# Attention transposes two steps and value products three steps behind the scores, with x roundings on GpSimd

### What is the reference?

```python
# attention: B=2, H=8, S=768, D=64; global keys: first 8; local band: 96 keys back
scores = q @ k.T / sqrt(D) - slope[h] * dist        # masked outside the band and the global keys
a = exp(scores - max);  a = a / (a.sum(-1) + 1e-9)
x = (a @ v)                                          # -> [1536, 512]
# mixture of 4 experts, all of them for each token
p = probs / (probs.sum(-1) + 1e-9)
x = sum_e p[:, e] * (relu(x @ w1[e]) @ w2[e])        # w1 512x1024, w2 1024x512
# SoLU layer
h = x @ w_in;  s = h * softmax(h);  out = (layernorm(s) * g_ln) @ w_out
```

### What was edited?

Transposes of exponentials run two steps behind the scores and value products three; the ring of exponentials (`neg_s`) has three steps instead of two. To make room, the second `pT` buffer shares memory with `w2s1`, so the second w2 split waits for the last value products and stands behind the last x sums. Everything that hangs on the value products (normalisation, transposing a pair, the x sums) moves one step later against the scores, and the loop is followed by one more step of drain. Two waits that another one covers are left out. For the first three periods the rounding of the four x sums moves from ScalarE to GpSimd; the last period keeps it on ScalarE.

```diff
-        neg_s = sb(att, "neg_s", [P, 2 * STEP_TILES, 2 * P], side="right")
-        pT = [sb(att, f"pT{i}", [P, 2, 4 * P], side="right") for i in range(2)]
+        neg_s = sb(att, "neg_s", [P, 3 * STEP_TILES, 2 * P], side="right")
+        pT = [sb(att, "pT0", [P, 2, 4 * P], side="right"), pT1]
...
-            return (STEP_TILES * b + 2 * m + e) % (2 * STEP_TILES)
+            return (STEP_TILES * (b % BL) + 2 * m + e) % (3 * STEP_TILES)
...
             def x_lo(j):
 
                 pool.wait_ge(xs_sum, START + 6 * j + 6)
+                pool.sem_inc(pool_waited, 1)
+                if j < OUTER - 1:
+                    for i in (5, 6, 4, 2):
+                        nc.gpsimd.tensor_copy(xs[:, j, 1, i], xs_sum_sb[:, j, 0, i]).then_inc(xs_cast, 1)
                 for n, i in enumerate((5, 6, 4, 2)):
-                    pool.wait_ge(xs_hi, START + 7 * j + 3 + n + 1)
+                    if j < OUTER - 1:
+                        pool.wait_ge(xs_cast, 4 * j + n + 1)
+                    else:
+                        pool.wait_ge(x_last, n + 1)
...
                 x_lo(OUTER - 2)
+                x_lo(OUTER - 1)
+                pool.wait_ge(values_done, START + UL * OUTER)
                 split_w2(1, 1)
...
             def turn_free(j, b):
 
                 for e in range(2):
-                    wait_copied(pe, *before(j, b, 1), e)
+                    if e or isinstance(j, int) or copied_by_dve(b - 1, 1):
+                        wait_copied(pe, *before(j, b, 1), e)
...
# TensorE, attention_step(j, b)
-                if b % STEPS_PAIR == 1 and begun(j, b - 2):
+                if b % STEPS_PAIR == 2 and begun(j, b - 3):
                     uneven_step(j, b)
                     return
-                if begun(j, b - 1):
-                    turn_free(j, b - 1)
+                if begun(j, b - 2):
+                    turn_free(j, b - 2)
                 for r in range(2):
-                    if begun(j, b - 1):
+                    if begun(j, b - 2):
...
-                    if begun(j, b - 2):
-                        for k in range(blocks_to_weigh(b - 2)):
-                            weigh_half(r, r, j, b - 2, 0, k)
-                            weigh_half(r, 1 - r, j, b - 2, 1, k)
-                    if b % STEPS_PAIR == STEPS_PAIR - 1 and begun(j, b - STEPS_PAIR):
+                    if begun(j, b - 3):
+                        for k in range(blocks_to_weigh(b - 3)):
+                            weigh_half(r, r, j, b - 3, 0, k)
+                            weigh_half(r, 1 - r, j, b - 3, 1, k)
+                    if b % STEPS_PAIR == 0 and begun(j, -1):
                         for k in range(3):
-                            turn_pair_half(r, r, j, b // STEPS_PAIR - 1, 0, k)
-                            turn_pair_half(r, 1 - r, j, b // STEPS_PAIR - 1, 1, k)
+                            turn_pair_half(r, r, j - 1, b // STEPS_PAIR, 0, k)
+                            turn_pair_half(r, 1 - r, j - 1, b // STEPS_PAIR, 1, k)
...
# TensorE, behind the loop
+                turn(OUTER, -2)
+                values(OUTER, -3)
+                turn_pair(OUTER - 1, 0)
+                turn(OUTER, -1)
                 values(OUTER, -2)
-                turn(OUTER, -1)
...
# ScalarE, attention_step(j, b)
-                if b == 0 and begun(j, -1):
+                if b == 1 and begun(j, -1):
                     even_turned(j - 1)
-                if b == STEPS_PAIR and begun(j, -1):
+                if b == STEPS_PAIR + 1 and begun(j, -1):
                     odd_turned(j - 1)
                 for t, i, e, m in tiles(b, j):
                     exps(j, b, t, i, e, m)
-                    if e == 1 and begun(j, b - 1) and not first_copy(j, b - 1, m):
-                        copy_pT(j, b - 1, m)
-                if b == 4 and begun(j, -1):
-                    sum_hi(j - 1, 5)
-                    sum_hi(j - 1, 6)
-                if b == 5 and begun(j, -1):
-                    sum_hi(j - 1, 4)
-                    sum_hi(j - 1, 2)
+                    if e == 1 and begun(j, b - 2) and not first_copy(j, b - 2, m):
+                        copy_pT(j, b - 2, m)
...
# VectorE, attention_step(j, b)
-                if b % STEPS_PAIR == STEPS_PAIR - 1 and begun(j, b - STEPS_PAIR):
-                    normalise(j, b // STEPS_PAIR - 1)
+                if b % STEPS_PAIR == 0 and begun(j, -1):
+                    normalise(j - 1, b // STEPS_PAIR)
                 if not (isinstance(j, int) and j == 0 and b < 2):
                     for t, i, e, m in tiles(b):
                         add_bias(j, b, t, i, e, m)
-                if first_copy(j, b - 1, 1):
+                if first_copy(j, b - 2, 1):
                     copy_first_pT()
-                elif begun(j, b - 1):
-                    copy_pT(j, b - 1, 1)
-                if b == 0 and begun(j, -1):
+                elif begun(j, b - 2):
+                    copy_pT(j, b - 2, 1)
+                if b == 1 and begun(j, -1):
                     even_sums(j - 1, halves[0])
-                if b == STEPS_PAIR and begun(j, -1):
+                if b == STEPS_PAIR + 1 and begun(j, -1):
                     odd_rest(j - 1, whole)
-                if b == STEPS_PAIR + 1 and begun(j, -1):
+                if b == STEPS_PAIR + 2 and begun(j, -1):
                     odd_sums(j - 1, *halves)
```

More of the change, by code:

```diff
@@ L133, in attention_experts_solu_kernel @@
         ws1, ws1_sum = two_ways(base, "ws1", [P, 2, SETS, 2, P])
+        with ExitStack() as same:
+            pT1 = sb(same, "pT1", [P, 2, 4 * P])
         w2s1 = sb(base, "w2s1", [P, 2, 2, DM], F32R)
@@ L370, in attention_experts_solu_kernel @@
         xs_lo = sem("xs_lo")
+        xs_cast = sem("xs_cast")
+        x_last = sem("x_last")
         g_iota = sem("g_iota")
@@ L765, in _ @@
                 split_w2(1, 1)
-                for j in range(OUTER - 1):
+                for j in range(OUTER):
                     x_lo(j)
-            x_lo(OUTER - 1)
             with pool.Fori(1, GROUPS // 2) as a:
@@ L948, in values @@
                                               pT[c % 2][:, e, (2 * m + half) * P:(2 * m + half + 1) * P],
-                                              v_sb[:, p, m, at, :], start=False, stop=(half == 1 and e == 1 and b == -1))
+                                              v_sb[:, p, m, at, :], start=(b == -3 and i == 0), stop=(half == 1 and e == 1 and b == -1))
                     mm.then_inc(values_done, 1)
@@ L954, in turn_pair @@
                 pe.wait_ge(normed, START + PAIRS * j + q + 1)
-                pe.wait_ge(xs_sum, START + 6 * j + 4 * q)
+                pe.wait_ge(xs_sum, START + 6 * j + 2 * q)
                 for i in range(QB):
@@ L1016, in weigh_waits @@
                 for e in range(2):
-                    wait_copied(pe, *before(j, b, 0), e)
+                    if e or isinstance(j, int) or copied_by_dve(b, 1):
+                        wait_copied(pe, *before(j, b, 0), e)
             def weigh_half(r, half, j, b, m, k):
@@ L1057, in uneven_step @@
             def uneven_step(j, b):
-                t, w = b - 1, b - 2
+                t, w = b - 2, b - 3
                 turn_free(j, t)
@@ L1084, in attention_step @@
                     scores(j, b)
-                if b % STEPS_PAIR == 1 and begun(j, b - 2):
+                if b % STEPS_PAIR == 2 and begun(j, b - 3):
                     uneven_step(j, b)
                     return
-                if begun(j, b - 1):
-                    turn_free(j, b - 1)
+                if begun(j, b - 2):
+                    turn_free(j, b - 2)
                 for r in range(2):
-                    if begun(j, b - 1):
+                    if begun(j, b - 2):
                         if r:
-                            first_round_turned(j, b - 1)
+                            first_round_turned(j, b - 2)
                         for k in range(4):
[L1095 to L1099, removed]
-                    if begun(j, b - 2):
-                        for k in range(blocks_to_weigh(b - 2)):
-                            weigh_half(r, r, j, b - 2, 0, k)
-                            weigh_half(r, 1 - r, j, b - 2, 1, k)
-                    if b % STEPS_PAIR == STEPS_PAIR - 1 and begun(j, b - STEPS_PAIR):
+                            if r and k < blocks_to_turn(b - 2, 0):
+                                turn_half(1, 1, j, b - 2, 0, k)
+                            turn_half(r, 1 - r, j, b - 2, 1, k)
+                            if not r and k < blocks_to_turn(b - 2, 0):
+                                turn_half(0, 0, j, b - 2, 0, k)
+                    if begun(j, b - 3):
[3 more added lines that the diff above has]
+                    if b % STEPS_PAIR == 0 and begun(j, -1):
                         for k in range(3):
-                            turn_pair_half(r, r, j, b // STEPS_PAIR - 1, 0, k)
-                            turn_pair_half(r, 1 - r, j, b // STEPS_PAIR - 1, 1, k)
```

(27 more changed lines are left out.)

### Where does the old version spend its time?

The page is one execution under the profiler, slowest core; times in us unless marked ns, Lnnn a source line. Parts: engine busy times, 40 slices in busy tenths (PEclk is TensorE's granted clock), DMA queues, the critical chain, the costliest instruction groups (busy, mean ns, idle before and its releaser), DMA issues.

```text
span 732.2 us, 13750 instructions
## 1 busy us (share of the span) xinstructions
PE 723.5 (99%) x4522; PEld 646.1 (88%) x4522; DVE 515.1 (70%) x1029; ACT 224.9 (31%) x421; POOL 350.7 (48%) x395
## 2 busy tenths in 40 slices
PE   8999999999999999999999999999999999999998
PEld 7888899899988899988999888999889888888887
DVE  5787688766667766767767677676677658767772
ACT  5778732111111111211111111112124465433332
POOL 4558545526154272533625345262529986432400
DMA  7844300100110101100001100000033000000001
GB/s 218 257 121 136 107 32 3 56 30 30 56 30 29 29 29 32 54 29 29 29 29 57 29 29 29 29 29 0 0 115 115 1 0 15 15 30 29 15 30 44
DMA packets 38229, 36.15 MB, mean 49 GB/s; under 512 B 14512, under 2 KB 31152, under 8 KB 38192
## 3 DMA queue, kind: packets, MB, share of 16 engines
q1 hardware_dynamic: 36448, 33.46, 15.0%
q10 hardware_dynamic: 1744, 2.23, 0.9%
HBM read 32.54 MB, written 3.15 MB: 49 GB/s over the span
## 4 chain that ended last, share of the span: by engine, by line
PE 96%; DVE 2%; issue 1%; DMA 0%; ACT 0%; POOL 0%; DVEq 0%; ACTq 0%
PE y_ps L900 36%; PE p_ps L880 32%; PE o_ps L1032 5%; PE out_ps L1295 3%; PE out_ps L1294 3%; PE out_ps L1293 3%; PE up_ps L1265 3%; PE up_ps L1263 3%; PE up_ps L1264 3%; PE s_ps L918 2%; PE lnT_ps L1278 1%; PE pT_ps L1001 1%; DVE x_pair L1810 1%; PE xr_ps L1178 1%; PE o_ps L947 1%
## 5 line engine op out<-in xcount | busy, mean ns | idle before, releaser
L900 PE MATMUL y_ps<-w2s,hs 128*128 128x512 f32 x1140 | 265.4, 390 | 0.0
L900 PEld LDWEIGHTS y_ps<-w2s,hs 128*128 128x128 f32 x1140 | 213.4, 188 | 43.4 <-issue 0.3
L880 PE MATMUL p_ps<-xs,ws 128*128 128x384 f32 x1344 | 240.1, 335 | 0.0
L880 PEld LDWEIGHTS p_ps<-xs,ws 128*128 128x128 f32 x1344 | 234.5, 188 | 2.6
L1762 DVE SCALAR_TENSOR_TENSOR acc<-y_ps,pr,acc 128x512 f32<-128x512 f32 x178 | 132.6, 748 | 64.0 <-PE y_ps L900 60.1
L1375 ACT ACTIVATE hs<-hs_sum 128x384 fp32r<-128x384 f32 x128 | 67.2, 525 | 148.1 <-DVE hs_sum L1727 82.0
L1746 DVE SCALAR_TENSOR_TENSOR hs<-hs_sum,hs 128x384 fp32r<-128x384 f32 x128 | 96.7, 756 | 19.7 <-ACT hs L1375 19.5
L686 POOL CAST w2s<-raw_sum 128x1024 fp32r<-128x1024 f32 x16 | 16.6, 1040 | 172.7 <-PE y_ps L900 172.7
L1370 ACT ACTIVATE kept<-p_ps 128x384 f32<-128x384 f32 x32 | 15.8, 492 | 232.0 <-PE p_ps L880 232.0
L1032 PE MATMUL o_ps<-v_sb,pT 64*128 64x65 f32 x640 | 45.5, 276 | 3.4 <-DVE x_pair L1810 3.4
L1388 ACT ACTIVATE neg_s<-neg_s,row 128x256 f32<-128x256 f32 (+1 forms) x96 | 42.0, 483 | 20.4 <-DVE row L1784 20.2
(11 more groups left out here) (219 smaller groups left out, 1020.2 us busy)
## 6 DMA issues: line engine op xcount, KB each, us to landing
raw_sum<-in_w SPq DMA_DIRECT2D x28, 512.0 KB, 3.5
qk<-in_qkW SPq DMA_DIRECT2D x16, 256.0 KB, 3.4
qk<-in_qkW SPq DMA_DIRECT2D x31, 128.0 KB, 3.5
v_sb<-in_v SPq DMA_DIRECT2D x16, 192.0 KB, 3.0
out<-o_sb SPq DMA_DIRECT2D x11, 256.0 KB, 2.0
raw_sum<-in_w ACTq DMA_DIRECT2D x4, 512.0 KB, 6.3
raw_sum<-in_w_in SPq DMA_DIRECT2D x1, 2048.0 KB, 7.8
wout_lo_a_sum<-in_w_out SPq DMA_DIRECT2D x1, 1792.0 KB, 7.5
```

What stands on the lines that cost most here:

```text
L880: mm = nc.tensor.matmul(bank, ws[slot][:, w, part, kk, :], xs[:, 2 * bt + kk, x, part, :], start=(kk == 0 and w == 1 and x == 1), stop=(kk ...
L900: mm = nc.tensor.matmul(mixed_at(s, t), hs[ring][:, h, b, tok], w2s[slot][:, w, f, :], start=(f == 0 and h == 1 and w == 1), stop=(f == 1 ...
```

### How fast was the old version?

| | before |
|---|---|
| time, median of 3 | 733.94 us |
| profiled execution, its own time | 734.0 us |
| its span | 732.2 us |
| TensorE busy | 723.5 us (99%) |
| VectorE busy | 515.1 us (70%) |
| ScalarE busy | 224.9 us (31%) |
| GpSimd busy | 350.7 us (48%) |
| one attention period (56.3 to 78.0 us): TensorE, VectorE, ScalarE, GpSimd busy | 20.49, 17.09, 16.64, 17.82 of 21.70 us |
| granted TensorE clock there | 1.00 |

### What happened to the run time?

The kernel now needs 0.92% more time.

The changed kernel takes 741.30 us (median of 6 runs, 739.21 to 741.88), the kernel before 734.07 us beside it (6 runs, 733.8 to 734.64). The ratio is 1.0092, with a 95% interval of 1.0079 to 1.0106: 7.2 us slower.

A forecast was written before the change was run, and what follows sets the result against it. TensorE was taken to bound the attention stage. From 733.94 us, 0.4 us gained in the periods and 0.3 at the start, against 0.3 lost in the drain, gave about 733.5 us, range 732.0 to 735.0.

The forecast's parts named there:

- the sum: Whole kernel: 733.94 us, less 0.4 for the periods and 0.3 at the start, plus 0.3 for the drain: about 733.5 us.
- The start: TensorE's 1.23 us idle ahead of the first transposes: the third step's scores can fill it, 0.3 us saved.
- The periods: Attention periods of two pairs: shorter waits save 0.4 to 0.6 us, unshadowed scores cost 0.5; 0.1 gained each, 0.4 in all.
- The drain: End of attention: the longer drain runs transposes on full arrays with no scores around, 0.3 us lost.
- Roundings on GpSimd: Attention periods: ScalarE loses four roundings per period, off the path; GpSimd has idle time for them.
- The rival that the forecast named: Attention: waits for exponentials also slow busy TensorE, each of eight normalisations loses 0.3 us: 731.5 us; over 0.2% faster given 0.26.

### Why was the prediction wrong?

**The main cause: the granted clock, which the sum did not have.** The step that failed is that the forecast of 733.5 us took every duration and every wait at full clock, as in the trace of the kernel before, and put a change of the clock at nothing without a reason; the kernel took 741.3 us. With the longer lag TensorE's clock falls to 1.2 GHz three times in attention, for 13.7 us in all (about 6.9 us from 11.7 us of the span on, 3.4 from 49.2, 3.4 from 93.6). TensorE is busy all through these stretches, so about half of that, 6.8 us, is lost. What shows it: with zero matmuls put into the longer waits and the rest of the changed kernel as it is, the clock stays at 1.00 and the time is 734.73 us, 6.6 us less, level with the kernel before (ratio 1.0004, 0.9994 to 1.0014). With eight such matmuls at the start alone it is 737.01 us. Of the 7.2 us lost, 6.6 come back with the clock.

**What TensorE did before each fall.** It was never idle for long: the longest wait ahead of a fall is 0.80 us. Near the start it was busy for 2.95 of the 4 us from 8 to 12 us, where the kernel before was busy for 3.80; the wait of the kernel before lies earlier, in one piece of 1.23 us. Over the 6 us up to there both kernels were busy for the same 4.59 us (first the kernel after, then before), with 48 matmul records against 66:

```profile
6.00:12.00 6.00, 4.59 (x48) 3.64 (x46) 5.01 (x28) 5.10 (x14) 2.92 (x6) 0.97 1.18 305
6.00:12.00 6.00, 4.59 (x66) 3.66 (x62) 4.85 (x24) 4.68 (x12) 2.70 (x5) 1.00 1.09 279
```

Ahead of the second fall stand the waits in the step with the odd x sums:

```profile
46.59 0.58 PE L1014 MATMUL pT_ps<-ident,neg_s 64*128 64x64 f32 x8 [0.44 <-ACT pT L1415]
47.97 0.89 PE L1046 MATMUL o_ps<-v_sb,pT 64*128 64x65 f32 x12 [0.80 <-DVE x_pair L1822]
```

Ahead of the third stand two of the drain, the second of them behind the pair's normalisation on VectorE, which ends at 92.13 us:

```profile
91.00 0.63 PE L940 MATMUL pT_ps<-ident,neg_s 128*128 128x128 f32 x4 [0.46 <-ACT pT L1415]
92.23 1.55 PE L959 MATMUL o_ps<-v_sb,pT 128*128 128x65 f32 x12 [0.60 <-issue]
...
91.17 0.96 DVE L1822 TENSOR_TENSOR x_pair<-o_ps,sums 128x768 f32<-128x768 f32 x1
```

The same pair of waits, 0.42 and 0.75 us, stands at 69.66 and 71.04 us with no fall behind it, and the kernel before has like ones too (0.78 us at 42.82, 64.56 and 86.28 us). The longest wait of the changed kernel's attention, 1.60 us ahead of 26.50 us with one of 0.37 us shortly before it, has no fall behind it either. So the length of a single wait does not decide it. The executions differ as well: the changed kernel's six had mean clocks from 0.990 to 0.995, and of 19 and 23 executions of the kernel before that ran beside the experiments two and three had a clock below 1 (734.4 us at full clock, 737.9 in the one at 0.995). Why a given wait is followed by a fall stays open. The Trainium skill, "TensorE: Matmul & The Clock Gate", section "A second HAM failure mode: psum-queue depth-cycling", tells of another kernel in which short idles between groups of matmuls come often enough to make the clock go down and up. The trace agrees, with falls behind waits of 0.80 us and less.

**The start: forecast 0.3 us saved, measured about 0.7 us lost.** The step was that scores of the third step fill the wait ahead of the first transposes. They do, but they wait 0.35 us for their own load, and the fourth step's scores then wait 0.76 us for VectorE to finish the third's. The transposes of the second step start at 11.41 us instead of 9.89, and the first value products, in the chain that ended last, at 12.00 instead of 10.61: 1.4 us later. Of this 0.7 us are no loss: it is the time of the fourth step's scores (0.71 us in the chain of the kernel before), which now stand ahead of the value products and are absent from the drain. The forecast looked at the wait that went away, and not at the loads and the two score banks, which set the pace there.

**The experts' shares: not in the sum.** Moving the normalisation by a step put it behind the four VectorE instructions that compute the experts' shares (22.55 to 24.49 us), which used to come after it. TensorE waits 1.60 us there. From the first value products of the first pair to those of the second it took 9.98 us before and 14.50 after, of which 3.4 are the clock's: about 1.1 us are lost. About 0.5 us comes back, since in the kernel before the same instructions made the following stretch between two normalisations longer (11.08 us against 10.60 for the same stretch a period later). With the instructions moved behind the first normalisation the kernel took 740.56 us, 736.87 to 746.00 in four runs, so that no gain can be told from the clock's scatter.

**The periods: right in direction, and too low.** The forecast was that short waits ahead of the transposes go, that the wait for the normalised pair stays, and that a period gains 0.1 us. Two pairs took 21.73 us before (53.42 to 75.15 us) and 21.44 after (59.87 to 81.31 us): 0.29 us. All of it is in the second pair (10.59 us before, 10.27 after); the first, whose normalisation stands behind the odd x sums, took 11.14 us before and 11.17 after. The forecast took three waits of weight loads, 1.0 us, for waits for exponentials. In the trace of the kernel before only the shortest of them, 0.23 us ahead of 70.82 us, ends right behind exponentials (70.75 us); the other two end right behind ScalarE's copies of transposed blocks (63.14 and 74.22 us), which the change does not remove. Which saving makes up the 0.29 us no run shows.

**The drain: 0.3 us lost by the forecast, about 0.2 measured at full clock.** The added step stands ahead of the loop's last normalised pair. The stretch up to this pair's value products took 11.13 us before (75.15 to 86.28 us) and 10.92 after (81.31 to 92.23 us), though 0.71 us of scores are missing from it: 0.5 us lost. From there to the first expert product it is 5.0 us before and 6.45 after; half of the 3.4 us at half clock there is 1.7 us, so that 0.2 to 0.3 us come back. With zero matmuls in the waits and a full clock the same stretch took 4.79 us.

**Roundings on GpSimd: right.** Alone in the kernel before they give 734.36 us, ratio 0.9997 (0.9988 to 1.0007).

**The account.** Start +0.7, shares +0.6, periods about -1.0, drain +0.2, together some +0.6 at full clock, read off at the same pieces of work in the two traces; the clock adds about 6.8 to that, which makes the 7.4 us by which the spans differ (739.6 and 732.2 us). The run with the waits filled at full clock shows +0.3 (734.73 against 734.38 beside it). The rival that the forecast named, a gain of 2 us through less stretching of TensorE's work, had the right sign for the periods and lacked the clock as well. The range, 732 to 735 us, holds what the kernel would take at full clock (about 734.7), in part by luck, as the misses of the start and the shares go against that of the periods; it does not hold what the kernel took.

### What carries over to other kernels?

A TensorE that is 98 or 99% busy over the kernel can still sit near a fall of its clock in a stage of many short waits. A new order of the work moves these waits, of less than a microsecond here, and can bring such a fall even where their sum does not grow: over the first 12 us it did not. Look at the granted clock of each stretch before explaining a longer time by waits, and test it by adding matmuls of zeros in the waits: if more work makes the kernel faster, it was the clock. And a software pipeline made one step deeper also moves its first and last turns past one-off work, such as setup code between prologue and loop.

### What was not expected of the hardware?

- The clock fell behind waits of 0.35 to 0.80 us, on an engine that before the first fall was busy for 2.95 of 4 us, and not behind one of 1.60 us. It stayed at 0.50 for 6.9, 3.4 and 3.4 us, though TensorE was fully busy in them.
- Eight matmuls of zeros at the start took 4.3 us off a kernel of 741 us, and with some in the longer waits of later steps too the clock stayed at 1.00 in all ten executions. The zero operands did not keep them from it.
- Mean clocks come mostly in steps over executions: 1.000, 0.998, 0.995, 0.993, 0.991. One stretch of 3.4 us at half clock in a span of 736 us is 0.998, two are 0.995. With the shares moved it went as low as 0.984, in the slowest execution of all (746.00 us).
